# Holding back part of the first expert's weights, and loading each expert's weight pieces in the order of their use

**Trace summary.** One profiled execution on the slowest core, in us unless ns is written; L12 is line 12 of the kernel. 1 busy time (PEld: TensorE's weight loads), 2 busy tenths in 40 slices (PEclk: granted clock), 3 DMA queues, 4 the chain that ended last, 5 costly groups with the idle time before them and its releaser, 6 DMA issues.

```text
span 980.5 us, 18920 instructions
## 1 busy us (share of the span) xinstructions
PE 888.9 (91%) x6939; PEld 793.5 (81%) x6939; DVE 516.0 (53%) x1775; ACT 419.7 (43%) x1178; POOL 415.1 (42%) x426
## 2 busy tenths in 40 slices
PE   4879999999999999999999999739798979999995
PEld 3668888888898888887888889528687878899995
DVE  5767557555455566564655433353565466633311
ACT  5756455444344435453444221131343424454531
POOL 5578233233232323342332222043554746687731
PEclk9899999999999999999999999759898989999998
DMA  6343111110111001111000010060533443466401
GB/s 193 107 146 115 35 53 47 41 33 18 54 30 39 25 30 54 33 34 54 17 17 23 1 39 1 22 196 19 178 127 117 137 131 125 145 202 192 153 17 33
DMA packets 35500, 74.37 MB, mean 76 GB/s; under 512 B 4816, under 2 KB 5072, under 8 KB 35408
## 3 DMA queue, kind: packets, MB, share of 16 engines
q1 hardware_dynamic: 31088, 62.79, 20.0%
q0 software_dynamic: 3072, 9.44, 3.2%
q10 hardware_dynamic: 1248, 0.92, 0.3%
HBM read 63.70 MB, written 9.44 MB: 75 GB/s over the span
## 4 chain that ended last, share of the span: by engine, by line
PE 78%; DVE 13%; issue 3%; DMA 2%; POOL 1%; ACT 1%; ACTq 0%; DVEq 0%; SPq 0%; POOLq 0%
PE bank L560 21%; PE bank L573 17%; PE bank L682 10%; PE bank L699 9%; PE bank L539 5%; PE bank L528 4%; PE bank L515 4%; PE bank L611 3%; DVE prob L862 2%; DVE hot L993 2%; DVE hid L895 2%; PE bank L588 1%; DVE pT_lo L879 1%; DVE w_lo L1029 1%; PE bank L651 1%
## 5 line engine op out<-in xcount | busy, mean ns | idle before, releaser
L1057 POOL TENSOR_TENSOR h_lo<-hid,h_hi 128x256 fp32r<-128x256 f32 x144 | 106.3, 738 | 339.3 <-ACT h_hi L757 339.1
L895 DVE TENSOR_SCALAR hid<-bank,alpha 128x256 f32<-128x256 f32 x144 | 69.6, 483 | 225.5 <-PE bank L560 225.3
L757 ACT ACTIVATE h_hi<-hid 128x256 fp32r<-128x256 f32 x144 | 60.0, 417 | 278.9 <-PE bank L573 274.5
L1029 POOL TENSOR_TENSOR w_lo<-ew_stage,w_hi 128x512 fp32r<-128x512 f32 x110 | 139.0, 1286 | 77.7 <-ACT w_hi L794 77.2
L573 PE MATMUL bank<-wo_hi,h_hi 128*128 128x512 f32 x288 | 118.5, 411 | 0.0
L573 PE MATMUL bank<-wo_hi,h_lo 128*128 128x512 f32 x288 | 113.6, 394 | 0.0
L573 PE MATMUL bank<-wo_lo,h_hi 128*128 128x512 f32 x288 | 113.0, 392 | 0.0
L560 PE MATMUL bank<-x_hi,wi_hi 128*128 128x256 f32 x576 | 96.3, 290 | 0.0
L560 PE MATMUL bank<-x_lo,wi_hi 128*128 128x256 f32 x576 | 92.7, 283 | 0.0
L560 PE MATMUL bank<-x_hi,wi_lo 128*128 128x256 f32 x576 | 92.7, 283 | 0.0
L560 PEld LDWEIGHTS bank<-x_hi,wi_hi 128*128 128x128 f32 x576 | 84.4, 191 | 8.8 <-issue 0.2
(11 more groups left out here) (142 smaller groups left out, 2011.8 us busy)
## 6 DMA issues: line engine op xcount, KB each, us to landing
ew_stage<-moe_w SPq DMA_DIRECT2D x64, 512.0 KB, 3.9
raw<-qkv SPq DMA_DIRECT2D x40, 384.0 KB, 3.1
y_rows<-w_raw SPq DMA_DIRECT2D x18, 256.0 KB, 2.0
w_raw<-moe_w_in SPq DMA_DIRECT2D x16, 256.0 KB, 3.2
w_raw<-moe_w_out SPq DMA_DIRECT2D x16, 256.0 KB, 3.0
bias<-c_bias ACTq DMA_DIRECT2D x1, 768.0 KB, 6.2
xg<-y_rows,tok_idx POOLq DMA_INDIRECT x24, 3.8
result<-o_row,tok_idx POOLq DMA_INDIRECT x24, 3.2
```

Source lines behind the costliest of these rows:

```text
L757: s.activation(h_hi[:, n % 2, :], hid[:, n % 2, :], ACT.Copy).then_inc(h_hi_done, 1)
L895: step(v.tensor_scalar(hid[:, k, :], h, 0.0, alpha[:, f:f + 1], ALU.min, ALU.mult))
L1029: eng.tensor_sub(half_of(w1_lo, w2_lo, n, h), ew_stage[:, n % NSTAGE, h * D:(h + 1) * D], half_of(w1_hi, w2_hi, n, h)).then_inc(signal, 1)
L1057: g.tensor_sub(h_lo[:, n % 2, :], hid[:, n % 2, :], h_hi[:, n % 2, :]).then_inc(h_lo_done, 1)
```

**Old kernel.**

| what | value |
|---|---|
| time, median of 3 runs | 977.49 us (973.49 to 979.68) |
| the profiled execution's own time; its span | 982.33 us; 980.5 us |
| mean granted TensorE clock, as a share of full speed | 0.954 |
| TensorE matmul busy | 888.9 us (91%) |
| VectorE, ScalarE, POOL busy | 516.0, 419.7, 415.1 us |
| 640 to 660 us: TensorE matmul busy; DMA share; granted clock | 4.47 us; 0.76; 0.50 |
| 660 to 682 us: TensorE matmul busy; DMA share; granted clock | 21.91 us; 0.01; 0.86 |
| 682 to 694 us: TensorE matmul busy; DMA share; granted clock | 5.50 us; 0.66; 0.83 |
| a weight piece's load, issue to landing, median of 64 | 3.9 us |
| TensorE after 640 us, waits for gathered rows | 11.0 us in 2 waits, the longest 10.1 |
| the same for `hot` (the tokens' places); for a bank held by `e_lo`; for `xgT_lo`; for `full_e` | 10.1; 6.1; 5.2; 3.2 us |
| the same for weights | none listed |

**Computes.**

```python
B, H, S, D = 4, 8, 576, 64                  # attention: 2304 tokens of 512
scores = np.where(mask, scale * q @ k.T + bias, -1e9)   # mask: 0 <= rel < 128
x = softmax(scores) @ v                     # (2304, 512)
h = x @ w_in                                # (2304, 2048)
x = (np.maximum(h, 0) + alpha * np.minimum(h, 0)) @ w_out

logits = x @ w_gate                         # (2304, 8), cap = 2304 // 8 = 288
for idx in np.argsort(-logits.flatten()):
    tok, e = idx // E, idx % E
    if assigned[tok] >= 0 or counts[e] >= cap:
        continue
    assigned[tok] = e; counts[e] += 1
for e in range(8):
    mask = assigned == e
    out[mask] = np.maximum(x[mask] @ w1[e], 0) @ w2[e]   # w1: 512x1024, w2: 1024x512
```

**Patch.** In each expert the pieces are loaded and split in the order 0, 1, 4, 5, 2, 3, 6, 7. Pieces 0 to 3 belong to the up matmul (0 and 1 to its first four blocks of columns, 2 and 3 to its last four), pieces 4 to 7 to the down matmul, two of its eight blocks each. Every wait that counts pieces is moved to the new places. Before the fourth load of the first expert, the DMA queue's engine waits until the first expert's three gathers have landed.

```diff
 PIECES = 2 * DT
+ORDER = [0, 1, 4, 5, 2, 3, 6, 7]
+HELD = 3
...
-                ready("split_e", k * PIECES + (1 if f < F2T // 2 else 3), 1)
+                ready("split_e", k * PIECES + ORDER.index(1 if f < F2T // 2 else 3), 1)
...
-                ready("split_e", k * PIECES + DT + f // 2, 1)
+                ready("split_e", k * PIECES + ORDER.index(DT + f // 2), 1)
...
-            e, j = divmod(n, PIECES)
+            e, j = n // PIECES, ORDER[n % PIECES]
...
-                            n = 2 * k * PIECES + DT * (2 * f // F2T) + d + 1
+                            n = 2 * (k * PIECES + ORDER.index(2 * (2 * f // F2T))) + d + 1
...
-                    n = 2 * (k * PIECES + DT + f // 2 + 1)
+                    n = 2 * (k * PIECES + ORDER.index(DT + f // 2) + 1)
...
                 elif stage == "load_e":
                     n = k
-                    k1, j = divmod(n, PIECES)
+                    k1, j = n // PIECES, ORDER[n % PIECES]
+                    if n == HELD:
+                        d.wait_ge(d_gather[0], 16 * SG)
```

**Outcome.** Change in run time: +0.58%.

The changed kernel takes 984.12 us (median of 11 runs, 976.6 to 986.25), the kernel before 978.02 us in the same comparison: a ratio of 1.0058, 95% interval 1.0031 to 1.0084. The change costs 5.7 us (1.0058 x 978.02 - 978.02), between 3.0 and 8.2.

The account below looks back on a forecast made before the run. It took TensorE to wait for the first expert's gathered rows, then for ScalarE's copies behind splits of held pieces. Sum: 977.5 + 2.4 lost - 1.0 given back = 978.9; forecast 979 us, range 972 to 985.

Parts of the forecast that it names:

- The gain of the gather: First expert's gathered rows, weights held back: landing near 653.7 us in place of 656.6, a gain of 2.9 us at the transposes.
- The loss at ScalarE: Splits of held pieces ahead of ScalarE's copies: copies start near 659.85 us, not 657.40; matmuls near 662.5, 2.4 us lost.
- the routing of the next expert: The next expert's counts stand between the first expert's matmuls on TensorE, so its routing moves with them; no separate size.
- The 1 us given back by the new order: Later experts' down matmuls: the order of use relaxes their waits, estimated at only 1 us back.
- The rival that would have ended near 970: Matmuls of experts 1 to 6: new order removes most of 6.1 us (e_lo) and 3.2 us (full_e); no separate chance given.

**Why the prediction was right in its direction and range, and where it was short.**

**The main cause.** The change costs 5.7 us (medians of 984.12 and 978.02 us, a ratio of 1.0058) because ScalarE splits nine halves of the first expert's weights before it copies the gathered rows out of PSUM, and the hold makes the last three of them wait until the rows have landed and a load has followed. Counted, as all times here, from VectorE's write of the first expert's number, the rows reach TensorE 2.8 us sooner (13.11 us in place of 15.91), the copies start 2.8 us later (19.50 in place of 16.68), and so do the up matmuls (22.17 in place of 19.37). With five free pieces in place of three, so that no held piece stands ahead of the copies, the up matmuls start after 17.04 us and the kernel takes 974.66 us, 0.9965 of the time before; the change as made takes 1.0058 of it. With the hold alone, in the old order of the pieces, the loss is there (984.3 us, ratio 1.0053); with the change as made, every load as late, but the three splits put behind the copies, it is gone (978.84 us, ratio 1.0002).

**The gain of the gather: right.** The prediction said that with the weights held back the rows would land 2.9 us sooner, in about 3.1 us after their last issue. They took 3.18 us in place of 6.04. The runs that take the change apart show why: with the hold alone, no weight load beside it, the gather took 3.10 us; with the new order alone, beside weight loads, 6.59 us.

**The loss at ScalarE: right in kind, 0.4 us short.** The prediction saw that ScalarE would stand still before the halves of the held pieces; it added 0.3 us to issue the fourth piece, 3.9 us until it lands and 1.35 us until the fifth piece is there too. That put the fifth piece's landing 18.5 us after the number (659.2 - 640.72) and the matmuls 2.4 us later than before. Measured: 19.0 us (657.47 - 638.51) and 2.8 us. The issue and the load of the fourth piece took what was forecast, 4.17 us from the rows' landing to its split (651.57 to 655.74) against 4.2. What was too small is the step from the fourth piece to the fifth: 1.73 us (655.74 to 657.47) against 1.35, which had been read from the first two pieces of the kernel before.

ScalarE sits idle for 7.92 us, up to 655.74 us, while TensorE's first transposes start at 651.62 us and their rows wait to be copied until 658.01 us. The Trainium skill says, in "PSUM — Partial Sum Buffer", section "Engine vs sequencer instructions", that the queues of ScalarE, VectorE and GpSimd are strictly first in, first out; by that rule the trace agrees, with those 7.92 us.

The prediction also said that the routing of the next expert moves with the matmuls. It does: the second expert's number is written 41.70 us after the first in the kernel before and 43.65 us after it with the change, 1.95 us later.

**The 1 us given back by the new order: wrong, it is 0.** The prediction gave the order of use 1 us for later experts' down matmuls, and took it from an absence, TensorE's list of waits naming no weights; that absence says that nothing was there to win. With the new order alone the kernel took 979.32 us, 1.001 of the time before (0.9986 to 1.0033). This is the step of the sum that failed: without it the sum would have been 979.9.

**The rival that would have ended near 970: wrong.** It said that the new order spares routing steps forced between matmuls. On the four computing engines the instructions stand in exactly the same order in both kernels, and TensorE's waits on banks held by `e_lo` (the low part of an expert's relu; 6.1 us) and on `full_e` (routing's mark of the full experts; 3.2 us) are unchanged. Nothing was forced that the order could relax. The 3.2 us are a single wait, and what it waits behind is a slow subtraction on VectorE (last section).

**The part that was not in the sum: the clock.** The prediction carried the loss at the first expert to the end one for one. In the profiled pair only 1.95 of the 2.80 us are left at the third relu (ScalarE's relu of the third block of columns), because TensorE comes to the higher of its two clock levels sooner after its start. The view by stretches shows the granted clock of 664 to 666 us as 0.51 before and 0.97 after (1.2 and 2.4 GHz are 0.5 and 1), though the matmuls began at 660.09 us before and at 660.68 us after; the first 18 up matmuls took 4.69 and 4.17 us. That stretch, before and after (us, busy time of PE, PEld, DVE, ACT, POOL with the instructions, granted clock, DMA share, GB/s):

```profile
664.00:666.00 2.00, 2.00 (x25) 1.70 (x23) 0.44 (x3) 1.34 (x3) 2.00 (x3) 0.51 0.00 0
```

```profile
664.00:666.00 2.00, 2.00 (x30) 1.75 (x30) 0.62 (x3) 1.94 (x4) 2.00 (x2) 0.97 0.00 0
```

Then 2.16 us are added up to the end, in which TensorE's busy time for the same 2,639 matmuls rises from 273.16 to 275.47 us and no other engine's does, apart from TensorE's own weight loads. One such place lies just behind the wait for the second expert's tokens: from 696 to 698 us the granted clock is 0.83 before and 0.50 after.

It is not this pair alone. Over all executions the median of the mean granted clock is 0.959 for the kernel before, 0.953 for the change and 0.953 for the hold alone; it is 0.957 for the order alone, 0.962 for the hold after five pieces, and 0.958 for the change with the three splits behind the copies. That last kernel starts its matmuls 2.7 us sooner than the kernel before, and yet has no higher clock; its first relu, which follows the first block's up matmuls, comes 0.2 us later. So an early start is not enough: the six kernels stand in the order of their first relu, from the hold after five (20.32 us after the number) to the change as made (25.46 us). That is an order of six medians and no test. Why the granted clock stays low for longer was not taken apart, and no run shifts that part without changing anything else; so of the measured 5.7 us (3.0 to 8.2) about 2 us are shown at the first expert, about 2 us are seen as clock in one pair of profiles, whose first is one of the slower executions of the kernel before, and the rest lies within the interval.

**Range and chances.** 984.12 us lies inside 972 to 985, at its upper end, and the change is within 1%, which had 0.89. The forecast itself was 979 us, by its sum a loss of 1.4 us, about a quarter of the 5.7 that were measured. The mechanism at the first expert was seen ahead; that the time stayed inside the range owes to the width of the range, since the later matmuls' clock was in no term.

**What to carry to other kernels.**

Before a transfer is held back, read down the queues of all engines that wait for it, from the place where it is consumed: what stands behind it there waits too, whether or not it needs the data. Here holding cost nothing as long as the pieces that the consumer's queue takes first were left free (five pieces, 974.66 us; with three, 984.12). Beyond that, either hold fewer or move the consumer's instruction behind what must not wait, and then look at what it blocks next: with the splits behind the copies the relu was the next to wait.

An order of loads that relaxes a wait was worth nothing here, where the list of waits didn't show that wait (ratio 1.001).

**What the runs showed of the hardware that was not expected.**

One subtraction on VectorE, the low part of a half of a weight piece, took 4.32 us. The timeline of VectorE in the kernel before, and in the run with the hold after five pieces:

```profile
797.02 4.32 DVE L1029 TENSOR_TENSOR w_lo<-ew_stage,w_hi 128x512 fp32r<-128x512 f32 x1
```

```profile
792.83 1.85 DVE L1031 TENSOR_TENSOR w_lo<-ew_stage,w_hi 128x512 fp32r<-128x512 f32 x1
```

The shortest of these 18 subtractions in the kernel before takes 0.676 us. This one runs beside four subtractions of POOL on other halves, back to back from 795.82 to 800.78 us in the kernel before, and ends 0.56 us after them; in the other run POOL's four go from 790.37 to 795.81 us, 5.44 us in place of 4.96, and VectorE's ends within them. Routing's `full_e` stands behind this subtraction on VectorE, and TensorE waits for it, first in the kernel before and then in the other run:

```profile
801.84 0.19 PE L626 MATMUL bank<-steps_c,ones 128*128 128x32 bf16 x1 [3.18 <-DVE full_e L951]
```

```profile
795.18 0.19 PE L628 MATMUL bank<-steps_c,ones 128*128 128x32 bf16 x1 [0.72 <-DVE full_e L953]
```

This is the whole of the 3.2 us that TensorE's list of waits puts down to `full_e`. The kernel after has the long form too (4.33 us), so it is no part of the change's cost, but it is a difference of 2.5 us between single profiles: VectorE's busy time from the third relu on is 142.65 us before and 140.16 us with the hold after five pieces. Of the 3.0 us by which that run is shorter from the third relu on (305.55 us in place of 308.59), most is this and not the hold. The profile of the new order alone has the short form as well (1.85 us) at a ratio of 1.001; how often either form comes in the executions that were not profiled is not known, so how much of the ratio of 0.9965 the hold earned by itself stays open beyond the 2.65 us by which its third relu comes sooner.

The Trainium skill says in "SBUF — State Buffer", section "Who interferes with whom", that a VectorE instruction with two inputs in SBUF contends with a GpSimd instruction that reads SBUF. By that rule the trace agrees, with 4.32 us in place of 0.676. Here the time spans the rest of POOL's four instructions, from 797.02 us on.
